# Moving operand of the two feed-forward products read alternately from the tile's two halves

## What was changed

The moving operand of `up` (all phases but the last) and of `down` is read in the order 0, n/2, 1, n/2 + 1, ... instead of 0, 1, 2, ... So the columns of h and of y come out in a changed order. Each product changes it once more. With 512 columns the four products of a tile need 16 turns altogether, which the copy of y1 out of PSUM makes good in one read with a step of 16 elements; for the last tile, where only the first block turns, the step is 4.

```diff
+        by_turns = lambda x: x.rearrange("p (a b) -> p b a", a=2)
+
+        turned_back = lambda x, m: x.rearrange("p (b m) -> p m b", m=m)
...
                     act.wait_ge(y_done, CB * ph.number + c + 1)
-                    act.activation(y1raw[:, c, 0:ph.n], ph.y[c][:, 0:ph.n], ACT.Copy).then_inc(y1_out, 1)
+                    n_turns = 4 if isinstance(ph.tile, int) and ph.tile == NT - 1 else 16
+                    act.activation(y1raw[:, c, 0:ph.n].rearrange("p (m b) -> p m b", m=n_turns),
+                                   turned_back(ph.y[c][:, 0:ph.n], n_turns), ACT.Copy).then_inc(y1_out, 1)
...
+                streamed = (lambda x: x) if ph is PH[-1] else by_turns
                 product(h_ps[f % N_H][:, 0:ph.n],
                         [(lambda x, c=c: w[:, x, c, f * P:(f + 1) * P],
-                          lambda x, c=c: ph.x[:, x, c, 0:ph.n]) for c in range(CB)]).then_inc(u_up, 1)
+                          lambda x, c=c: streamed(ph.x[:, x, c, 0:ph.n])) for c in range(CB)]).then_inc(u_up, 1)
...
                     mm = product(ph.y[c][:, 0:ph.n],
                                  [(lambda x: w[:, x, f, c * P:(c + 1) * P],
-                                   lambda x: gp[:, f % N_H, x, 0:ph.n])], f == 0, f == FB - 1)
+                                   lambda x: by_turns(gp[:, f % N_H, x, 0:ph.n]))], f == 0, f == FB - 1)
```

## The program it belongs to

```python
qn = q / (norm(q, axis=1) + 1e-06); kn = k / (norm(k, axis=1) + 1e-06)
a = softmax(kn.T @ qn / tau)                  # 256 x 256
x = (v @ a)                                   # 6016 x 256
h = x @ w_in1                                 # 256 -> 2048
x = where(h > 0, h, exp(min(h, 0)) - 1) @ w_out1
h = x @ w_in2
out = (h / (1 + exp(-h))) @ w_out2            # 6016 x 256
```

## Baseline

| what | value |
|---|---|
| median of 3 runs | 1125.82 us (1121.5 to 1126.94) |
| the profiled execution: its time, its span | 1125.11 us, 1123.3 us |
| TensorE matmul busy | 1116.8 us, 4,944 instructions |
| TensorE weight load busy | 916.1 us |
| VectorE busy | 647.8 us |
| ScalarE busy | 439.8 us |
| mean granted TensorE clock | 0.998 of full speed |

### Profiler output for the unedited kernel

The page is one execution under the profiler, slowest core; times in us unless marked ns, Lnnn a source line. Parts: engine busy times, 40 slices in busy tenths (PEclk is TensorE's granted clock), DMA queues, the critical chain, the costliest instruction groups (busy, mean ns, idle before and its releaser), DMA issues.

```text
span 1123.3 us, 14121 instructions
## 1 busy us (share of the span) xinstructions
PE 1116.8 (99%) x4944; PEld 916.1 (82%) x4944; DVE 647.8 (58%) x1106; ACT 439.8 (39%) x729; POOL 0.8 (0%) x7
## 2 busy tenths in 40 slices
PE   9899999999999999999999999999999999999999
PEld 8788888888888888888888888888888888889888
DVE  6698754654655564464465465465456446447444
ACT  5565542442443343343343244244233334334321
POOL 0000000000000000000000000000000000000000
PEclk9999999999999999999999999999999999999999
DMA  8833101101101010010110110110100001001001
GB/s 293 259 113 94 38 1 19 19 0 19 19 0 19 0 19 10 9 19 0 19 19 0 19 19 0 19 19 0 19 3 15 14 0 19 1 1 20 1 1 33
DMA packets 108039, 33.34 MB, mean 30 GB/s; under 512 B 95856, under 2 KB 100592, under 8 KB 108016
## 3 DMA queue, kind: packets, MB, share of 16 engines
q1 hardware_dynamic: 108016, 33.04, 12.1%
HBM read 26.87 MB, written 6.16 MB: 29 GB/s over the span
## 4 chain that ended last, share of the span: by engine, by line
PE 99%; DMA 1%; DVE 0%; ACT 0%; issue 0%; SPq 0%; POOL 0%; DVEq 0%; POOLq 0%
PE bank L672 93%; PE bank L683 3%; PE bank L770 2%; DMA early_qk<-k 1%; PE bank L703 0%; DVE early_square_sums L538 0%; PE bank L692 0%; ACT early_squares L448 0%; DVE early_scores L579 0%; PE bank L696 0%; ACT early_scores L467 0%; PE bank L714 0%; DVE small L582 0%; DVE out_tile L661 0%; SPq L355 0%
## 5 line engine op out<-in xcount | busy, mean ns | idle before, releaser
L672 PE MATMUL bank<-g_parts,w_out_parts 128*128 128x512 f32 (+1 forms) x2208 | 569.6, 393 | 0.0
L672 PEld LDWEIGHTS bank<-g_parts,w_out_parts 128*128 128x128 f32 x2208 | 413.9, 188 | 95.5
L620 DVE TENSOR_TENSOR g_parts<-g_raw,g_parts 128x512 fp32r<-128x512 f32 (+1 forms) x384 | 262.1, 682 | 50.9 <-ACT g_parts L488 30.4
L672 PE MATMUL bank<-y1T_parts,w_in_parts 128*128 128x512 f32 x1056 | 275.0, 395 | 0.0
L672 PE MATMUL bank<-vT_parts,a_w_in 128*128 128x512 f32 (+1 forms) x1056 | 269.2, 390 | 0.0
L513 ACT ACTIVATE g_raw<-bank 128x512 f32<-128x512 f32 (+1 forms) x192 | 113.0, 588 | 345.1 <-PE bank L672 337.6
L672 PEld LDWEIGHTS bank<-y1T_parts,w_in_parts 128*128 128x128 f32 x1056 | 198.3, 188 | 47.6
L672 PEld LDWEIGHTS bank<-vT_parts,a_w_in 128*128 128x128 f32 x1056 | 197.4, 188 | 44.1
L640 DVE CAST g_parts<-g_raw 128x512 fp32r<-128x512 f32 (+1 forms) x192 | 80.8, 421 | 240.5 <-ACT g_raw L513 240.4
L510 ACT ACTIVATE exp_h<-bank 128x512 f32<-128x512 f32 (+1 forms) x192 | 112.9, 588 | 263.0 <-PE bank L672 262.9
L633 DVE TENSOR_SCALAR exp_h<-exp_h 128x512 f32<-128x512 f32 (+1 forms) x192 | 80.7, 421 | 157.8 <-ACT exp_h L510 157.7
(11 more groups left out here) (62 smaller groups left out, 254.4 us busy)
## 6 DMA issues: line engine op xcount, KB each, us to landing
early_qk<-q SPq DMA_DIRECT2D x23, 256.0 KB, 3.4
early_qk<-k SPq DMA_DIRECT2D x23, 256.0 KB, 4.3
out<-out_tile SPq DMA_DIRECT2D x45, 128.0 KB, 2.6
v_in<-v SPq DMA_DIRECT2D x44, 128.0 KB, 3.1
early_w_in<-w_in SPq DMA_DIRECT2D x2, 1024.0 KB, 8.0
early_w_out<-w_out SPq DMA_DIRECT2D x2, 1024.0 KB, 10.8
weight_stage<-w_in SPq DMA_DIRECT2D x4, 512.0 KB, 5.8
weight_stage<-w_out SPq DMA_DIRECT2D x4, 512.0 KB, 3.9
```

Of the source, the lines that this page charges most:

```text
L620: dve.tensor_tensor(part(1), g_sb[:, f % 2, 0:ph.n], part(0).bitcast(F32), ALU.subtract).then_inc(u_lo, 1)
L672: mm = pe.matmul(dst, lhsT, rhs, start=first and n == 0, stop=last and n == len(todo) - 1)
```

## A guess before measuring

TensorE's matmul pace was taken to bound the kernel. Removing the whole loss on 4,416 turned matmuls, with evictions of y1 costing nothing on the chain, gave 1125.8 - 57 = 1069 us, range 1058 to 1132.

## Timing with the edit

The kernel now needs 6.8% less time.

The kernel with the change takes 1048.48 us (median of 4 runs, 1047.17 to 1049.03) against 1125.37 us for the kernel before in the same runs (4 runs, 1121.5 to 1126.94). The ratio is 0.932, with a 95% interval of 0.9294 to 0.9345: 77 us less. Faster was forecast, but the time lies 20 us under the forecast and outside its range.

The account below looks back on a forecast made before the run.

Parts of the forecast that it names:

- TensorE alone sets the time: Whole kernel: TensorE is busy for 1116.8 of 1123.3 us and makes up 99% of the chain that ended last.
- the contiguous read loses time in proportion to its columns: Matmuls read in order: 0.442 ns a column against 0.417 at 2.4 GHz, about one cycle in 17 lost.
- alternation hides this: Turned matmuls of both products: reading two halves by turns removes the loss; an estimate which no row proves.
- one stretch of memory to the next: Moving operand of four-byte elements: the loss was estimated to lie in reading on contiguously between stretches, whose size was not given.
- each long matmul saves 13 ns, 57 us in all: Turned matmuls of 512 columns save 512 x 0.025 = 13 ns each if the loss goes entirely; 57 us over all 4,416.
- 0.442 ns a column and 6 ns an instruction: Old matmul pace, split using 512-column matmuls and pairs of 256- and 384-column ones, all late in the kernel.
- the old pace at 232.3 ns: Mean of 144 matmuls of 512 columns from 1047.41 to 1080.86 us in the kernel before.
- the eviction of y1 with its step of 16 elements costs nothing: The 24 evictions of y1 may grow from 0.59 us but have almost a whole phase, so cost nothing on the chain.
- The other side: Turned matmuls: one column in two cycles, about 427 ns; 0.86 ms more, about 1980 us; chance nearly a third.

## Looking back

### Why the time fell, and why the prediction was too cautious

The main cause is the pace of TensorE's matmuls. Reading the float32r moving operand by single columns from the tile's two halves takes 215.8 ns for 512 columns, where reading it in order takes 233.3 ns; over 4,416 matmuls (192 of them with 384 columns, 162.5 ns in place of 176.0) on an engine that is 98 to 99% of the chain that ended last, this is 76.5 of the 77 us gained. Turned in the first product alone, that product went at 215 to 216 ns, the other stayed at 233 ns, and the time fell by 39.4 us.

The prediction's points, one by one:

- That TensorE alone sets the time, and that only the pace matters: right. Busy time of TensorE fell by 77.5 us, that of the other engines hardly moved, and nothing new entered the chain.
- That the contiguous read loses time in proportion to its columns and that alternation hides this: right as far as it went. The loss that went away is 17.5 ns at 512 columns and 13.5 at 384, nearly in proportion. The prediction called this an estimate, and no row supported it; that the sign came out right was in part luck, as its chances (0.45 for faster) say. The picture of "one stretch of memory to the next" was vague, and the natural form of it, a loss at each 64-byte stretch, was refuted: alternation over 4 columns, inside one such stretch, gave the full gain.
- That each long matmul saves 13 ns, 57 us in all: wrong, and this term carries the miss. It measured 17.5 ns. There were two parts. The prediction split the old pace into 0.442 ns a column and 6 ns an instruction, and took the 6 ns for a cost of the instruction that would stay; after the change 215.8 - 512 x 0.4167 leaves 2.4 ns, and 162.5 - 384 x 0.4167 leaves 2.5, so a column now takes just its cycle and some 3.6 of the 6 ns belonged to the loss too (4,416 x 3.6 = 16 us). And it read the old pace at 232.3 ns late in the kernel, while most of the kernel went at 233.3 (4,416 x 1 = 4 us). 57 + 16 + 4 = 77.
- That the eviction of y1 with its step of 16 elements costs nothing: right, 588 ns after and 591 before.
- The other side, a fetch for each lone column at 427 ns: it didn't happen with alternation, but a price of that size is real. Plain steps of 2 and of 16 columns took 452 and 435 ns, and such a kernel 2041 us, near the 1980 that was named. To give it nearly a third was fair to the rows of before, which had no strided operand; the prediction just couldn't tell the two orders apart.

The old trace alone gave a bound that didn't need the split. A fixed cost can't be told from a loss by two shapes that are both read in order; a floor of 512 columns at 2.4 GHz (213.3 ns), with the loss of unknown form, bounded the gain at 233.3 - 213.3 = 20 ns a matmul, 88 us, and the range should have reached down to about 1038 us. The Trainium skill, "TensorE: Matmul & The Clock Gate", section "Wait — 56ns, not 53.3ns?", has the start-to-start time of warm back-to-back matmuls as columns over 2.4 GHz and about 2.5 ns, 215.7 ns for 512. The trace after agrees, at 215.8; the trace before, at 233.3, does not, and there the measurement decides. An estimate from that page's figure, had the order brought the matmuls down to it, is a gain of 233.3 - 215.7 = 17.6 ns a matmul.

What gives the gain, by the orders measured (512 columns):

| order | ns a matmul |
|---|---|
| in order | 233 (227 in the kernel's first part) |
| by turns from the two halves | 216 |
| by turns over a distance of 16, of 4 columns | 215 to 216 |
| by turns over a distance of 2 | 233 |
| by turns from the halves, step of 2 in each | 233 |
| runs of 16, of 4, of 2 from the halves | 240, 250, 328 |
| round four quarters | 275 |
| plain step of 2, of 16 | 452, 435 |

A model of two streams, the columns at even and at odd places of the order, each reading pieces of 16 bytes, says 216 where a stream stays in a piece for four of its columns, 233 where it changes after two, and about 430 where it changes at each. It names the right side of the border between 216 and 233 in all the cases with two interleaved sequences, two of them (the distance of 4; the step of 2 in each half) before they were measured. It doesn't hold in full: it wanted 430 ns for four quarters and for runs of 2, which took 275 and 328, and 233 for runs of 16 and of 4, which took 240 and 250. A piece just left may be kept to some extent; that wasn't tested. Why the read in order loses 17.5 ns and not another amount stays open. The same order lost 1 ns less late in the kernel (232.3) and took only 226.7 ns in the first part, where another tile is streamed, so something beside the order plays a part; the weight loads that run beside every matmul and the accesses of the other engines were not varied.

The Trainium skill, "SBUF — State Buffer", section "Door 1: The DMA port swizzle", has lines of 16 bytes and wants at least two consecutive hits on a line for full bandwidth. The size agrees with the border found between distances of 2 and 4 columns. The rule on consecutive hits doesn't: by turns from the halves no two consecutive columns share a line, and this is the fastest order (216 ns), while the plain step of 2 has two consecutive hits on each line and takes 452. The measurement decides.

### What to carry to other kernels

Where TensorE sets the time and its moving operand is float32r, compare the pace of its matmuls, from their starts, with columns over the granted clock: here the gap was 20 ns at 512 columns, and an order of reading took 17.5 of them away, 7% of the time. Alternate single columns between two places at least 4 columns apart (4, 16 and 256 were measured), each walked in order; avoid a plain step (452 ns against 233 in order) and short runs (250 and 328 ns with runs of 4 and 2). The new order of columns can be carried through elementwise work for free and undone in a PSUM eviction that has to be made anyway.

### What the hardware showed that was not expected

- A float32r matmul of 512 columns read in order takes 233.3 ns in most of this kernel at the full granted clock (226.7 in its first part), and not 213.3 and a small constant; by turns it takes 215.8, and 384 columns 162.5, which is 2.4 to 2.5 ns over one cycle a column. A non-contiguous order can be the faster one.
- What a non-contiguous order costs depends on its form: 0, 256, 1, 257 takes 216 ns; 0, 1, 256, 257 takes 328; 0, 2, 4, 6 takes 452; and 0, 256, 2, 258 takes 233.
- ScalarE's read of PSUM with a step of 16 elements (64 bytes) is as fast as a contiguous one: 588 ns against 591 on average.
